# A third staging buffer for the input weights, and their low parts formed on VectorE, in a gated scan with two dense layers

**Profile.** The page is one execution under the profiler, slowest core; times in us unless marked ns, Lnnn a source line. Parts: engine busy times, 40 slices in busy tenths (PEclk is TensorE's granted clock), DMA queues, the critical chain, the costliest instruction groups (busy, mean ns, idle before and its releaser), DMA issues.

```text
span 1992.0 us, 28720 instructions
## 1 busy us (share of the span) xinstructions
PE 1973.5 (99%) x8722; PEld 1630.1 (82%) x8722; DVE 1580.4 (79%) x2433; ACT 1252.5 (63%) x2205; POOL 103.4 (5%) x117
## 2 busy tenths in 40 slices
PE   9899999999999999999999999999999999999999
PEld 6788888888888888888888888888888888888887
DVE  5688888888888888888888787787777877878776
ACT  6577777777777777777665455554555545555454
POOL 4500000000000000000341000000000000000000
PEclk9999999999999999999999999999999999999999
DMA  3210110101101011011020010110101101011000
GB/s 111 75 51 26 49 43 21 54 31 42 42 21 63 30 33 42 21 63 45 26 70 27 19 43 1 42 42 0 42 0 42 42 0 42 0 42 42 0 21 21
DMA packets 38216, 71.13 MB, mean 36 GB/s; under 512 B 3361, under 2 KB 5921, under 8 KB 38177
## 3 DMA queue, kind: packets, MB, share of 16 engines
q1 hardware_dynamic: 38176, 70.66, 10.6%
HBM read 45.75 MB, written 24.90 MB: 35 GB/s over the span
## 4 chain that ended last, share of the span: by engine, by line
PE 92%; DVE 4%; ACT 2%; issue 1%; DMA 1%; POOL 0%; ACTq 0%; DVEq 0%; POOLq 0%
PE y_ps L339 16%; PE y_ps L341 16%; PE y_ps L340 16%; PE x_ps L329 8%; PE x_ps L331 8%; PE x_ps L330 8%; PE q_ps L329 4%; PE q_ps L331 4%; PE q_ps L330 4%; PE p_ps L329 2%; PE p_ps L331 2%; PE p_ps L330 2%; DVE g_lo L860 1%; DMA wi_stage<-w_in 1%; PE y_ps L440 1%
## 5 line engine op out<-in xcount | busy, mean ns | idle before, releaser
L609 ACT CAST g_hi<-full 128x512 fp32r<-128x512 f32 (+1 forms) x768 | 473.1, 617 | 272.7 <-DVE full L854 113.7
L860 DVE TENSOR_TENSOR g_lo<-full,g_hi 128x512 fp32r<-128x512 f32 (+1 forms) x768 | 513.3, 689 | 140.4 <-ACT g_hi L609 135.6
L339 PE MATMUL y_ps<-g_hi,wo_hi 128*128 128x512 f32 (+1 forms) x1536 | 596.5, 388 | 2.5 <-DVE g_lo L860 2.5
L341 PE MATMUL y_ps<-g_hi,wo_lo 128*128 128x512 f32 (+1 forms) x1536 | 595.0, 387 | 0.0
L340 PE MATMUL y_ps<-g_lo,wo_hi 128*128 128x512 f32 (+1 forms) x1536 | 595.0, 387 | 0.0
L566 ACT COPY part<-x_ps 128x512 f32<-128x512 f32 (+1 forms) x552 | 319.8, 579 | 231.5 <-PE x_ps L331 226.5
L339 PEld LDWEIGHTS y_ps<-g_hi,wo_hi 128*128 128x128 f32 x1536 | 288.6, 188 | 64.3 <-DVE g_lo L860 4.8
L341 PEld LDWEIGHTS y_ps<-g_hi,wo_lo 128*128 128x128 f32 x1536 | 288.4, 188 | 57.3
L340 PEld LDWEIGHTS y_ps<-g_lo,wo_hi 128*128 128x128 f32 x1536 | 288.6, 188 | 56.8
L329 PE MATMUL x_ps<-x_hi,wi_hi 128*128 128x512 f32 (+1 forms) x736 | 287.1, 390 | 0.1
L331 PE MATMUL x_ps<-x_hi,wi_lo 128*128 128x512 f32 (+1 forms) x736 | 285.8, 388 | 0.0
(11 more groups left out here) (95 smaller groups left out, 1825.0 us busy)
## 6 DMA issues: line engine op xcount, KB each, us to landing
gate<-f_logit SPq DMA_DIRECT2D x44, 256.0 KB, 2.7
drive<-x SPq DMA_DIRECT2D x44, 256.0 KB, 2.9
y<-y_out SPq DMA_DIRECT2D x22, 512.0 KB, 2.8
raw<-y SPq DMA_DIRECT2D x22, 512.0 KB, 4.4
out<-y_out SPq DMA_DIRECT2D x21, 512.0 KB, 2.8
wi_stage<-w_in SPq DMA_DIRECT2D x16, 256.0 KB, 2.9
wo_stage<-w_out SPq DMA_DIRECT2D x16, 256.0 KB, 3.5
y_out<-f_logit SPq DMA_DIRECT2D x4, 224.0 KB, 3.8
```

Of the source, the lines that this page charges most:

```text
L339: nc.tensor.matmul(bank, hi, g_hi[:, g % 2, c, :W], start=start, stop=False, skip_group_check=True)
L341: return nc.tensor.matmul(bank, lo, g_hi[:, g % 2, c, :W], start=False, stop=stop, skip_group_check=True)
L609: nc.scalar.copy(g_hi[:, g % 2, c, :W], full[:, c, :W]).then_inc(g_hi_ready, 1)
L860: nc.vector.tensor_tensor(g_lo[:, par, c, :W], full[:, c, :W], g_hi[:, par, c, :W].bitcast(F32), ALU.subtract).then_inc(g_split, 1)
```

**Starting point.**

| what | value |
|---|---|
| median of 3 runs | 1992.2 us (1991.83 to 1993.0) |
| time of the profiled execution | 1993.8 us |
| its span in the trace | 1992.0 us |
| PE busy | 1973.5 us (99%) |
| DVE busy | 1580.4 us (79%) |
| ACT busy | 1252.5 us (63%) |
| POOL busy | 103.4 us (5%) |
| chain that ended last | PE 92%, DVE 4%, ACT 2% |
| granted PE clock, whole span | 0.999 |

**Reference program.**

```python
f = lower_bound + (1 - lower_bound) * sigmoid(f_logit)
h = f[:, t] * h + (1 - f[:, t]) * x[:, t]      # for every t; y[:, t] = h
h1 = y @ w_in1;  y1 = (h1 - tanh(h1)) @ w_out1
h2 = y1 @ w_in2; out = maximum(0.01 * h2, h2) @ w_out2
```

**Modification.**

- w_in gets three staging buffers instead of two. The transfer of group n in the first tile then waits for the low parts of group n-3 instead of n-2, and the order of the transfers is adapted.
- The low parts of all weights (w_in, its sums, w_out) are formed on DVE instead of POOL. POOL keeps the four sums of a group, and starts them only at a given point of the slot (after PE's C22 block in the first tile, after a c11 addition later).
- The first squashes (tanh) wait for f_logit alone; x is waited for by DVE. ACT rounds the first group's w_in ahead of X11, and the next group's w_in ahead of the squash in every slot.
- ACT copies the finished y_ps banks out (drain) one at a time, between other operations of the slot, instead of two in a row. It rounds T1 one step earlier, at the end of the tile before.
- The dummy matmuls at the start go from 50 to 34, those between the two halves of the first group from 8 to 12.

The core of the diff:

```diff
-WARM = 50
+WARM = 34
-FILL = 8
+FILL = 12
-        wi_stage = sb("wi_stage", [P, 2, 8, P], F32)
+        wi_stage = sb("wi_stage", [P, 3, 8, P], F32)
             def load_wi(n):
                 g = n % GROUPS
-                if n >= GROUPS + 2:
-                    sp.wait_ge(wi_ready, n - GROUPS - 1)
-                elif n >= 2:
-                    sp.wait_ge(sum_w_ready, n - 1)
+                if n >= GROUPS + 3:
+                    sp.wait_ge(wi_ready, n - GROUPS - 2)
+                elif n >= 3:
+                    sp.wait_ge(sum_w_ready, n - 2)
...
             def first_squash(i):
                 j = FIRST_ORDER[i]
-                act.wait_ge(first_in[i], 32)
+                act.wait_ge(first_logit_in[i], 16)
...
             # ScalarE, plain_slot (the first tile)
                 plain_bend(g, C11)
-                if g == 0:
-                    plain_w_round(1)
+                if g + 1 < GROUPS:
+                    plain_w_round(g + 1)
                 if g in (1, 2, 3, 4):
                     squash(1, g - 1)
                     forget_gate(1, g - 1)
                 round_g(0, g, C11, W_FIRST)
-                if 1 <= g and g + 1 < GROUPS:
-                    plain_w_round(g + 1)
                 wo_round(g)
...
                 plain_bend(g, C12)
+                if g == 7:
+                    x_round(1, T1)
             # ScalarE, slot (all other tiles)
                 if g == 0:
-                    x_round(s, T1)
                     x_round(s, T4)
...
                 if layer == 1:
                     bend(s, g, C22, W)
+                if g == 7 and preps:
+                    x_round(s + 1, T1)
                 if g == 0:
                     drain(s - 1, 0, 0)
-                    drain(s - 1, 0, 1)
                 if layer == 1:
                     bend(s, g, C21, W)
                 else:
                     leak(s, g, W)
                 round_g(s, g, C22, W)
                 if g == 0:
+                    drain(s - 1, 0, 1)
+                round_g(s, g, C21, W)
+                if g == 0:
                     drain(s - 1, 1, 0)
-                round_g(s, g, C21, W)
             # ScalarE, start
             first_squash(0)
+            first_forget_gate(0)
             first_squash(1)
+            first_forget_gate(1)
+            plain_w_round(0)
             first_x_round(X11, 0, 0)
-            plain_w_round(0)
...
             # VectorE: plain_w_split, sum_w_split, wi_split, wo_split come here from GpSimd
+            def sum_w_split(n):
+                dve.wait_ge(sum_w_hi_ready, n + 1)
+                nc.vector.tensor_tensor(
+                    wi_lo[:, n, S1:, :], wi_stage[:, n % 3, 4:8, :], wi_hi[:, n, S1:, :].bitcast(F32), ALU.subtract
+                ).then_inc(sum_w_ready, 1)
...
             # VectorE, plain_slot
                     split_g(g - 1, 1 - par, C12, W_FIRST)
+                    sum_w_split(g - 1)
...
                 if g in (1, 2, 3, 4):
                     scan(1, g - 1)
+                if g + 1 < GROUPS:
+                    plain_w_split(g + 1)
...
                 make_plain_g(g, C21)
+                wo_split(g)
             # VectorE, slot
                 make_g(q, par, C11, W, layer)
+                j = taken_over(s, g, WI_SLOT)
+                if j is not None:
+                    wi_split(GROUPS + j)
...
                 make_g(q, par, C21, W, layer)
+                j = taken_over(s, g, WO_SLOT)
+                if j is not None:
+                    wo_split(GROUPS + j)
             # VectorE, start
             first_x_split(X11, 0, 0)
+            plain_w_split(0)
+            first_x_split(X21, 2, 1)
             drive_term(0, 2)
-            first_x_split(X21, 2, 1)
             # GpSimd, slot
                 if s == 0:
-                    if g >= 1:
-                        sum_w_split(g - 1)
-                    if g + 1 < GROUPS:
-                        plain_w_split(g + 1)
-                    wo_split(g)
+                    pool.wait_ge(plain_done, plain_count(g, C22))
                     sum_weights(g)
                 j = taken_over(s, g, WI_SLOT)
                 if j is not None:
+                    pool.wait_ge(c11_ready, 8 * (s - 1) + g)
                     sum_weights(GROUPS + j)
-                    wi_split(GROUPS + j)
```

More of the change, by code:

```diff
@@ L133, in gated_scan_ffn_kernel @@
         consts_ready = sem("consts_ready")
-        first_in = [sem(f"first_in{i}") for i in range(4)]
+        first_logit_in = [sem(f"first_logit_in{i}") for i in range(4)]
+        first_x_in = [sem(f"first_x_in{i}") for i in range(4)]
         unit_in = [sem(f"unit_in{i}") for i in range(2)]
         raw_in = sem("raw_in")
-        wi_in = [sem(f"wi_in{i}") for i in range(2)]
+        wi_in = [sem(f"wi_in{i}") for i in range(3)]
         wo_in = [sem(f"wo_in{i}") for i in range(2)]
@@ L182, in load_wi @@
                 g = n % GROUPS
-                if n >= GROUPS + 2:
-                    sp.wait_ge(wi_ready, n - GROUPS - 1)
-                elif n >= 2:
-                    sp.wait_ge(sum_w_ready, n - 1)
+                if n >= GROUPS + 3:
+                    sp.wait_ge(wi_ready, n - GROUPS - 2)
+                elif n >= 3:
+                    sp.wait_ge(sum_w_ready, n - 2)
                 sp.dma_start(
-                    wi_stage[:, n % 2, 0:4, :].rearrange("p c n -> p (c n)"),
+                    wi_stage[:, n % 3, 0:4, :].rearrange("p c n -> p (c n)"),
                     (w_in1, w_in2)[n // GROUPS][:, g * 4 * P:(g + 1) * 4 * P],
-                ).then_inc(wi_in[n % 2], 16)
+                ).then_inc(wi_in[n % 3], 16)
             def load_wo(n):
@@ L202, in first_unit @@
                 k, b = j // 2, j % 2
-                sp.dma_start(y_out[:, b, k, :W_FIRST], f_logit[k, :, b * seq:b * seq + W_FIRST]).then_inc(first_in[i], 16)
+                sp.dma_start(y_out[:, b, k, :W_FIRST], f_logit[k, :, b * seq:b * seq + W_FIRST]).then_inc(first_logit_in[i], 16)
                 if i == 0:
                     sp.dma_start(bound[:, :], lower_bound).then_inc(bound_in, 16)
-                sp.dma_start(full[:, i, :W_FIRST], x[k, :, b * seq:b * seq + W_FIRST]).then_inc(first_in[i], 16)
+                sp.dma_start(full[:, i, :W_FIRST], x[k, :, b * seq:b * seq + W_FIRST]).then_inc(first_x_in[i], 16)
             def load_unit(t, i):
@@ L244, in _ @@
             first_unit(3)
+            load_wi(1)
             load_wo(0)
-            load_wi(1)
+            load_wi(2)
             load_wo(1)
@@ L249, in _ @@
             load_unit(1, 1)
-            for n in range(2, 4):
-                load_wi(n)
-                load_wo(n)
+            load_wo(2)
+            load_wi(3)
+            load_wo(3)
+            load_wi(4)
             load_unit(1, 2)
-            load_wi(4)
             load_wo(4)
+            load_wi(5)
             load_unit(1, 3)
-            load_wi(5)
             load_wo(5)
+            load_wi(6)
             load_unit(2, 0)
-            load_wi(6)
             load_wo(6)
+            load_wi(7)
             load_unit(2, 1)
-            load_wi(7)
             load_wo(7)
@@ L282, in _ @@
             load_unit(s + 1, 3)
-            for n in (8, 9):
-                load_wi(n)
-                load_wo(n)
+            load_wi(8)
+            load_wo(8)
+            load_wi(9)
+            load_wo(9)
+            load_wi(10)
             sp.wait_ge(y_stored, 32)
@@ L289, in _ @@
             store(LAST - 1, 1, 1)
-            for n in (10, 11, 12):
-                load_wi(n)
-                load_wo(n)
+            load_wo(10)
+            load_wi(11)
+            load_wo(11)
+            load_wi(12)
+            load_wo(12)
             load_wi(13)
@@ L298, in _ @@
             load_wo(13)
-            for n in (14, 15):
-                load_wi(n)
-                load_wo(n)
+            load_wi(14)
+            load_wo(14)
+            load_wi(15)
+            load_wo(15)
             sp.wait_ge(y_stored, 32 * TILES)
@@ L487, in first_squash, with first_forget_gate @@
                 ).then_inc(squash_ready, 1)
+            def first_forget_gate(i):
+                j = FIRST_ORDER[i]
                 if i == 0:
@@ L510, in plain_w_round @@
             def plain_w_round(n):
-                act.wait_ge(wi_in[n % 2], 16 * (n // 2 + 1))
-                nc.scalar.copy(w21_place(x_hi, n), wi_stage[:, n % 2, 0, :])
-                nc.scalar.copy(wi_hi[:, n, W22:S1, :], wi_stage[:, n % 2, 1:4, :]).then_inc(plain_w_hi_ready, 1)
+                act.wait_ge(wi_in[n % 3], 16 * (n // 3 + 1))
+                nc.scalar.copy(w21_place(x_hi, n), wi_stage[:, n % 3, 0, :])
+                nc.scalar.copy(wi_hi[:, n, W22:S1, :], wi_stage[:, n % 3, 1:4, :]).then_inc(plain_w_hi_ready, 1)
             def sum_w_round(n):
                 act.wait_ge(sums_w_ready, n + 1)
-                nc.scalar.copy(wi_hi[:, n, S1:, :], wi_stage[:, n % 2, 4:8, :]).then_inc(sum_w_hi_ready, 1)
```

(49 more changed lines are left out.)

**Forecast.** It took TensorE as full from the second tile on, and late w_in transfers as holding the first tile's groups. 1992.2 - 11.5 - 1 - 1.3 + 1.5 = 1979.9; predicted 1979.5 us, range 1975 to 1985.

**Outcome.** The edit hardly moved the run time (-0.26%).

The changed kernel takes 1987.74 us (median of 10 runs, 1987.26 to 1988.75) beside 1993.23 us for the kernel before on the same chips: a ratio of 0.9974, 95% interval 0.9966 to 0.9982. It is faster, by about 5.5 us or 0.26%, some four tenths of the gain that was forecast, and the time lies outside the range.

The account below looks back on a forecast made before the run.

Parts of the forecast that it names:

- A third buffer closes six gaps of 1.9 us, minus 11.5.: First tile: a w_in transfer stands before each late group start; issuing it a slot earlier closes six gaps, minus 11.5 us.
- VectorE then holds 8.8 of 9.8 us; I add 1.5 for stalls.: Slots with a scan: VectorE gains about 2.2 us of low parts per slot, nearly full entering tile two; plus 1.5 us.
- The dip of the clock goes with the gaps, minus 1.: Granted clock's dip to 0.93 in one 25 us stretch should go with the first tile's gaps, minus 1 us.
- At the start minus 1.3.: Start: first real matmul moves from 13.73 to about 11.5, second half from 17.91 to about 16.6 us; minus 1.3 us.
- From the second tile on TensorE is full, so the drains are worth about 0.: From the second tile on: TensorE has no idle time, so reordering ScalarE's drains and T1's rounding gives about 0.
- At the change of layers about 0, give or take 2.: Layer 2 weight takeover: the same work moves from contended GpSimd to VectorE, at 85% there; about 0, give or take 2.
- The warning given: First tile's slots and eight takeovers: VectorE's near-full fixed order stalls TensorE 1 us each, ending about 1997 us; slower 0.02.

**Why the prediction was wrong.**

It forecast 1979.5 us, a gain of some 13 us, nearly all of it from the first tile; the gain was 5.5 us, and behind the first matmul of the first tile none of it came from there. The direction was right; the size and the place were not.

- **The main cause of the outcome.** In the changed kernel the first tile takes 95.7 us against 91.3 us before, because ScalarE and VectorE, each in its fixed order, wait for each other in a round (each handing work to the other once per slot) of 13.3 us wherever the next tile's squash is done (the squash slots). TensorE's 48 matmuls need 9.8 us. The low parts that were moved onto VectorE lengthened that round: with those of the first tile back on GpSimd the slots took 11.4 us and the kernel 1981.1 us. With the squash and forget gate moved to the end of the slot before instead, the changed kernel took 1976.0 us, 11.8 us less, and its first tile 83.4 us. The 5.5 us that were gained came from elsewhere. By the traces: 3.3 us from the ten tiles behind the first (mostly the order of ScalarE's drains), 4.1 us from the change of layers, 2.6 us from the earlier start, and against them the first tile's extra 4.4 us.
- **"A third buffer closes six gaps of 1.9 us, minus 11.5."** This is the step that failed: it took the wait for the w_in transfer for the only thing that kept the groups apart. The transfer's round was about 11.6 us (and the six gaps add up to 10.8 us in the trace of before, not 11.5). But opening one loop only brings the groups down to the next longest one, and that was 11.2 us: with the third buffer alone on the old kernel the time fell by 4.4 us to 1988.7 us, the squash slots stayed at 11.2 us, and only those behind them came near 9.9 us. With the gates moved as well it took 1980.8 us. With the gates moved but two buffers kept, it took 1994.8 us, no difference. The prediction said that a transfer stands before each start. The chain of waits of the old kernel shows one before five of six; before the group that starts at 55.29 us it runs 11.19 us through ScalarE's gate and VectorE, with no transfer, and that is the second loop with its length. VectorE's wait of 2.97 us for the gate in each squash slot was a second sign.
- **"VectorE then holds 8.8 of 9.8 us; I add 1.5 for stalls."** Busy time was taken as the limit, and it was the wrong measure. In the changed kernel VectorE had room (16.75 us busy in 25 us), but the low parts stand in series with ScalarE's work: 0.60 us for w_out, 0.87 for the sums, and 0.66 for w_in lengthen the round by 2.1 us, from 11.2 to 13.3 us. Putting the first tile's back on GpSimd saved 6.6 us, so the stalls that were put at 1.5 us came to 6.6.
- **"The dip of the clock goes with the gaps, minus 1."** The gaps stayed, and in the profiled launch the clock fell three times in the first tile instead of once (0.88, 0.98 and 0.93 in its stretches of 25 us, against 0.93 in one of before). After the wait that ended at 73.49 us ten matmuls start 0.34 to 0.37 us apart, the lower level, instead of 0.20: about 1.5 us, in a slot without a squash, where the loop leaves no slack to hide it. The other two fell into squash slots, where the chain of waits holds no TensorE. With the early gates all rows of the first tile show 1.00. Waits alone do not settle it: with the gates moved and two buffers kept, TensorE waited six times for 1.4 to 2.15 us in the first tile, and the clock stayed at 1.00. The Trainium skill, "TensorE: Matmul & The Clock Gate", section "HAM oscillation — how this bites in real kernels", tells of a PE that is throttled again at the wait of every round of its loop; this trace agrees in part, with three times behind five waits for w_out.
- **"At the start minus 1.3."** Nearly right: the first real matmul began 2.6 us earlier and group 1 began 1.8 us earlier, and with 50 and 8 dummy matmuls put back the time rose by 1.8 us to 1989.5 us.
- **"From the second tile on TensorE is full, so the drains are worth about 0."** Wrong by about 3 us. Each tile of layer 1 took 82.02 us, where a tile of layer 2 takes 81.60; with the drains spread and T1 rounded earlier it took 81.75, and that reordering alone on the old kernel brought 1990.8 us, 2.4 us less. The row had said 300.00 us busy of 300, but matmuls are drawn 0.39 us long at a distance of 0.23 us, so a gap of 0.17 us leaves no trace in it. The Trainium skill, "Perfetto Trace Analysis", section "Identifying the Most-Contended Engine", says that matmul busy time is no good measure of how close a kernel is to its limit, because matmuls are pipelined; the trace agrees, with 1320 starts against 1323 in equal rows of 300.00 us busy.
- **"At the change of layers about 0, give or take 2."** Mis-sized: 4.1 us. With only layer 2's low parts moved to VectorE the two tiles fell by 4.15 us and the time by 3.0 us, to 1990.3 us. The low part of w_in took GpSimd 2.46 us and VectorE 1.15 us, and one of VectorE's own subtractions fell from 1010 to 717 ns on average once GpSimd's large ones were gone: alone it takes 0.69 us, started beside one of them 1.49 to 2.61 us. The Trainium skill, "GPSIMD Engine Reference", section "8. Key points", says that GpSimd shares its SBUF interfaces with VectorE and contends with VectorE instructions that have two inputs there. The trace agrees: the six that started beside one of GpSimd's each ended 0.54 to 0.56 us behind it, and three subtractions with one input in PSUM kept their 0.62 us beside it. In the prediction only VectorE's extra load was counted, not that its other work would become faster.

The warning given, VectorE's fixed order stalling TensorE in every slot of the first tile, did come true there in the slots up to group 5; at the change of layers it did not.

**What to carry to other kernels.**

When a chain of waits points at one resource, look for the next longest loop before counting the whole gap as gain: read the chain through the whole stage, since one period of it that goes another way (here 11.19 us of one group in six) gives the next loop and its length; then take the engines that run in a fixed order and add up one round of their handovers. A repeated wait of the same length in each slot (here VectorE's 2.97 us for the gate) is a sign of such a loop, and no price: with two buffers its removal gave nothing. Work that is moved onto an engine with free time can still lengthen such a round, and making the operand one slot ahead is what takes it out: the best mix here, third buffer, gates one slot early, the first tile's low parts on GpSimd and layer 2's on VectorE, took 1973.0 us against 1993.3 us. For a pipelined TensorE compare matmul starts per stretch, or the length of equal tiles, not busy time.

**What the runs showed of the hardware that was not expected.**

- Low parts of weights (128 to 896 wide) are better on GpSimd in one stage and better on VectorE in another. In the first tile with early gates the kernel is faster by 3.0 us with them on GpSimd (1973.0 against 1976.0 us), though GpSimd is then busy for 22.75 us of 25 and VectorE still for 20.70 (21.28 with them). Why it is better there wasn't shown by a run of its own. At the change of layers the two tiles are 3.5 to 4.15 us shorter with them on VectorE.
- At the change of layers of the old kernel, each VectorE subtraction of 128x512 with both inputs in SBUF that started beside one of GpSimd's low parts ended 0.54 to 0.56 us behind it, so 0.69 us became 1.49 to 2.61 us: the price is that of GpSimd's remaining time, and an average of 1.01 us over all of them hides it.
- Where TensorE waited for 1 to 2 us every 11 to 13 us, the lower clock was granted in some launches and places and not in others: once in the first tile before, three times after, and not at all in the profiled launch of a kernel with six waits of 1.4 to 2.15 us (the old one with the gates moved). What decides it stays open.
